# Attention in four steps a pair of heads, and a router's logits in four column strips

## What was changed

In attention the first two blocks of query rows of a pair become one step, so that a pair has four; their scores stand side by side in a bank, one masking product serves both, and the first block of v is multiplied once with 256 columns. The order within a step changes too: turned probabilities come first, the turns of q and k, the memory products and the turned results behind them. In the router the weights are padded to 32 columns, and the four products of a row group write four strips of 32 partitions (one for each 128 columns of x) instead of adding up in one place; the 128 x 512 result is turned back by full turns, and VectorE adds the four strips. Turned pieces of x go through four banks. ScalarE's 20 squares stand behind the router: four after the last product, sixteen after the exponential of the sorting. The tables of the first sorting no longer lie over x. In the diff, "..." marks lines left out.

```diff
-        wr = sb("wr", [P, KC, EW])
+        wr = sb("wr", [P, KC, P // KC])
...
-        xTr = t_flat[:, 0:2 * C].rearrange("p (a c) -> p a c", a=2)
-        lgT = pr[0:EW, 2 * C:4 * C].rearrange("p (a n) -> p a n", a=2)
-        sq = pr[:, 0:C]
+        xTr = [pr[:, 0:KC * C].rearrange("p (a c) -> p a c", a=KC), flat[:, 0:KC * C].rearrange("p (a c) -> p a c", a=KC)]
+        lgT = t_flat[:, 0:2 * C].rearrange("p (a n) -> p a n", a=2)
+        at1 = at0 + C + 2 * MAXUS[0] + 1
+        ones = pr[:, at1:at1 + P]
...
-        row_hot = [over_x[:, 0:J * n].rearrange("p (j u) -> p j u", j=J) for n in UNIT]
...
+        row_hot = [t_flat[:, 0:J * n0].rearrange("p (j u) -> p j u", j=J),
+                   over_x[:, 0:J * n1].rearrange("p (j u) -> p j u", j=J)]
+        at_least = [pr[:, 0:J * (m0 + 1)].rearrange("p (j u) -> p j u", j=J),
+                    over_x[:, J * n1:J * (n1 + m1 + 1)].rearrange("p (j u) -> p j u", j=J)]
+        in_unit = [pr[:, J * (m0 + 1):J * (2 * m0 + 1)].rearrange("p (j u) -> p j u", j=J),
+                   over_x[:, J * (n1 + m1 + 1):J * (n1 + 2 * m1 + 1)].rearrange("p (j u) -> p j u", j=J)]
+        unit_hot = [flat[:, 0:J * 2 * m0].rearrange("p (j t u) -> p j t u", j=J, t=2),
+                    over_x[:, J * (n1 + 2 * m1 + 1):J * (n1 + 4 * m1 + 1)].rearrange("p (j t u) -> p j t u", j=J, t=2)]
...
-        lgT_ps = [pS[0:EW, 512 * n:512 * n + GT * P] for n in range(2)]
-        lg_ps = pA[:, 0:J * EW].rearrange("p (j e) -> p j e", j=J)
+        xr_ps = ring + [out_ps]
+        sq = ring[1][:, 0:C]
+        lgT_ps = [pS[:, 512 * n:512 * n + GT * P] for n in range(2)]
+        lg_ps = pS[:, 1024:1024 + GT * P]
...
-        def prob_jobs(i):
-            if i < 2:
-                return [(None, 0, i + 1)]
-            if i < NT - 1:
-                return [(0, 0, i + 1), (1, 0, i + 1)]
-            return [(None, 0, NT - 1), (None, NT - 1, NT)]
...
+        NS = NT - 1
+        STEPS = NP * NS
+        ROWS = [(0, 1)] + [(i,) for i in range(2, NT)]
+        def prob_jobs(t):
+            if t < NS - 1:
+                blocks = [(i, kb) for i in ROWS[t] for kb in range(i + 1)]
+                return [(h, blocks) for h in range(2)]
+            return [(None, [(NT - 1, kb) for kb in range(NT - 1)]), (None, [(NT - 1, NT - 1)])]
+        PJ = 2 * NS
...
+            if 2 <= s < STEPS + 2:
+                p, t = divmod(s - 2, NS)
+                ring_jobs += [("prob", p, (t, j)) for j in range(2)]
...
-            if 2 <= s < STEPS + 2:
-                p, i = divmod(s - 2, NT)
-                ring_jobs += [("prob", p, (i, j)) for j in range(len(prob_jobs(i)))]
...
             for s in range(STEPS + 2):
+                if s >= 2:
+                    keep_probs(*divmod(s - 2, NS))
+                p, t = divmod(s, NS)
+                if p == NP:
+                    continue
+                act.wait_ge(maxed, s + 1)
+                if t < NS - 1:
+                    for h in range(2):
+                        for n, i in enumerate(ROWS[t]):
+                            at = prob_at[i] + h * KW[i]
+                            src = score_ps[s % 2][:, h, n * P:n * P + KW[i]]
+                            nc.scalar.activation(probs[:, at:at + KW[i]], src, ACT.Exp,
+                                                 bias=nmax[:, p % 2, i, h:h + 1],
+                                                 accum_out=den[:, p % 2, i, h:h + 1]).then_inc(exped, 1)
+                else:
...
+            def square_rows(j0, j1):
+                for j in range(j0, j1):
+                    if j >= 1:
+                        act.wait_ge(r_squared, j)
+                    nc.scalar.activation(sq, x[:, j, :], ACT.Square, accum_out=lg2[:, j, E:E + 1]).then_inc(r_squared, 1)
             for l in range(2):
                 if l == 0:
-                    for m in range(0, G * KC, 2):
-                        act.wait_ge(r_turned, m + 1)
-                        nc.scalar.copy(xTr[:, 0, :], pT_ps[0][:, :]).then_inc(r_kept_act, 1)
-                        for j in range(m, m + 2):
-                            if j >= 1:
-                                act.wait_ge(r_squared, j)
-                            nc.scalar.activation(sq, x[:, j, :], ACT.Square, accum_out=lg2[:, j, E:E + 1]).then_inc(r_squared, 1)
+                    for g in range(G):
+                        if g >= 2:
+                            act.wait_ge(r_columns, g - 1)
+                        for c in range(0, KC, 2):
+                            act.wait_ge(r_turned, g * KC + c + 1)
+                            nc.scalar.copy(xTr[g % 2][:, c, :], xr_ps[c][:, :]).then_inc(r_kept_act, 1)
+                    act.wait_ge(r_columns, G)
+                    square_rows(0, 4)
...
+                if l == 0:
+                    square_rows(4, J)
...
-                if i == 1 and p:
-                    keep_out(p - 1, False)
                 if turns_at(s) is not None:
                     keep_turned(turns_at(s))
-                if i == 2 and p:
+                if t == 1 and p:
+                    keep_out(p - 1, False)
+                if mem_at(s) is not None:
+                    keep_memory(mem_at(s))
+                if t == 2 and p:
                     scale_local(p - 1)
                     keep_out(p - 1, True)
-                if mem_at(s) is not None:
-                    keep_memory(mem_at(s))
-                if i == 4 and p + 1 < NP:
+                if out_at(s) is not None:
+                    keep_local(out_at(s))
+                if t == 3 and p + 1 < NP:
                     make_phi(p + 1)
...
-                    for g in range(G):
-                        for c in range(1, KC, 2):
-                            dve.wait_ge(r_turned, g * KC + c + 1)
-                            nc.vector.tensor_copy(xTr[:, 1, :], pT_ps[1][:, 0:512]).then_inc(r_kept_dve, 1)
-                        dve.wait_ge(r_columns, g + 1)
-                        nc.vector.tensor_copy(lgT[:, g % 2, :], lgT_ps[g % 2]).then_inc(r_columns_kept, 1)
-                    dve.wait_ge(r_logits, 1)
-                    rlink(nc.vector.tensor_copy(lg[:, :, :], lg_ps[:, :, 0:E]))
-                    rlink(nc.vector.tensor_scalar(tmpj[:, :], lg_ps[:, :, E], 0.0, None, ALU.is_gt))
+                    def fold_columns(g):
+                        dve.wait_ge(r_columns_done, g + 1)
+                        nc.vector.tensor_reduce(lgr[:, g * GT:(g + 1) * GT, :],
+                                                lg_ps.rearrange("p (t c e) -> p t e c", t=GT, c=KC)[:, :, 0:EW, :],
+                                                X, ALU.add).then_inc(r_folded, 1)
+                    for g in range(G + 1):
+                        if g < G:
+                            if g >= 2:
+                                dve.wait_ge(r_columns, g - 1)
+                            for c in range(1, KC, 2):
+                                dve.wait_ge(r_turned, g * KC + c + 1)
+                                nc.vector.tensor_copy(xTr[g % 2][:, c, :], xr_ps[c][:, :]).then_inc(r_kept_dve, 1)
+                        if g >= 1:
+                            dve.wait_ge(r_columns, g)
+                            nc.vector.tensor_copy(lgT[:, (g - 1) % 2, :], lgT_ps[(g - 1) % 2]).then_inc(r_columns_kept, 1)
+                        if g >= 2:
+                            fold_columns(g - 2)
+                    fold_columns(G - 1)
+                    dve.wait_ge(r_folded, G)
+                    rlink(nc.vector.tensor_scalar(tmpj[:, :], lgr[:, :, E], 0.0, None, ALU.is_gt))
                     rlink(nc.vector.tensor_tensor(mask[:, :], tmpj[:, :], valid[:, :], ALU.mult))
-                    nc.vector.tensor_copy(lg2[:, :, 0:E], lg_ps[:, :, E + 1:EW]).then_inc(lg2_made, 1)
+                    rlink(nc.vector.tensor_copy(lg[:, :, :], lgr[:, :, 0:E]))
...
-                if l == 0:
+                if l == 1:
                     dve.wait_ge(x_stored, X_STORES)
...
+                for n, i in enumerate(ROWS[t]):
+                    for h in range(2):
+                        d = slice(h * D, (h + 1) * D)
+                        nc.tensor.matmul(dst[:, h, n * P:n * P + KW[i]], qT[p % 2][d, i * P:(i + 1) * P], kT[p % 2][d, 0:KW[i]],
+                                         start=n == 0, stop=False)
                 for h in range(2):
-                    d = slice(h * D, (h + 1) * D)
-                    nc.tensor.matmul(dst[:, h, 0:KW[i]], qT[p % 2][d, i * P:(i + 1) * P], kT[p % 2][d, 0:KW[i]],
-                                     start=True, stop=False)
-                for h in range(2):
-                    last = nc.tensor.matmul(dst[:, h, i * P:(i + 1) * P], identb[:, :], causal[:, :], start=False, stop=True)
+                    if t == 0:
+                        last = nc.tensor.matmul(dst[:, h, :].rearrange("p (a k) -> p a k", a=2)[:, :, 0:P], identb[:, :],
+                                                causal[:, :].unsqueeze(1).to_broadcast([P, 2, P]), start=False, stop=True)
```

(189 more changed lines are left out.)

50 lines of the change are left out of this document (20 added, 30 removed).

## The program it belongs to

```python
# q, k, v: (B=4, H=8, S=576, D=64); M_prev: (B, H, D, D); z_prev: (B, H, D); beta: (H,)
scores = q @ k.T / sqrt(D), masked above the diagonal
a = exp(scores - scores.max(-1)); a /= a.sum(-1) + 1e-9
q_p = where(q > 0, q, exp(q) - 1) + 1
mem = (q_p @ M_prev) / (q_p @ z_prev + 1e-6)
g = 1 / (1 + exp(-beta))
x = g * mem + (1 - g) * (a @ v)                    # laid out as (N=2304, D=512)

# first layer: w_gate (512, 8), w1 (8, 512, 1024), w2 (8, 1024, 512)
do = x @ w_skip > 0
p = softmax(x[do] @ w_gate); e = argmax(p)
x[do] += p[e] * (relu(x[do] @ w1[e]) @ w2[e])

# second layer: expert_emb (8, 512)
xn = x / (norm(x) + 1e-6); en = expert_emb / (norm(expert_emb) + 1e-6)
p = softmax(xn @ en.T / tau); e = argmax(p)
out = p[e] * (relu(x @ w1[e]) @ w2[e])
```

## Where the time went without the edit

| stretch of the span (us) | TensorE busy (us) | VectorE | ScalarE | granted clock |
|---|---|---|---|---|
| 100 to 200 (attention) | 99.53 | 70.79 | 64.02 | 1.00 |
| 200 to 280 | 75.17 | 42.13 | 45.47 | 0.96 |
| 280 to 300 | 14.25 | 9.63 | 6.13 | 0.90 |
| 300 to 320 (sorting) | 5.53 | 10.97 | 0.37 | 0.67 |

### Profiler output for the unedited kernel

One profiled execution on the slowest core, in us unless ns is written; L12 is line 12 of the kernel. 1 busy time (PEld: TensorE's weight loads), 2 busy tenths in 40 slices (PEclk: granted clock), 3 DMA queues, 4 the chain that ended last, 5 costly groups with the idle time before them and its releaser, 6 DMA issues.

```text
span 804.7 us, 13986 instructions
## 1 busy us (share of the span) xinstructions
PE 712.5 (89%) x5110; PEld 493.9 (61%) x5111; DVE 266.4 (33%) x694; ACT 259.8 (32%) x711; POOL 139.8 (17%) x144
## 2 busy tenths in 40 slices
PE   5999999999997963988791379999999999999994
PEld 3666666666665322655561366777867768677681
DVE  4677677677673254132222700000000010000000
ACT  3766666666653620322231011111111111111110
POOL 3112221221211021122232011111111111111111
PEclk9999999999998986899996569999999999999998
DMA  6445555555312400489944501110157820110100
GB/s 128 99 129 154 153 152 150 151 158 147 114 48 70 169 5 2 154 326 389 382 141 130 203 27 39 39 32 24 36 216 282 327 83 32 33 35 24 39 26 13
DMA packets 103435, 97.77 MB, mean 121 GB/s; under 512 B 71577, under 2 KB 76249, under 8 KB 103393
## 3 DMA queue, kind: packets, MB, share of 16 engines
q1 hardware_dynamic: 96640, 86.62, 33.0%
q0 software_dynamic: 5344, 10.55, 4.2%
q10 hardware_dynamic: 1408, 0.04, 0.1%
HBM read 89.78 MB, written 11.90 MB: 126 GB/s over the span
## 4 chain that ended last, share of the span: by engine, by line
PE 82%; DMA 8%; DVE 4%; issue 3%; SPq 1%; POOL 0%; ACT 0%; DVEq 0%; POOLq 0%
PE out_ps L1305 18%; PE pS L1292 15%; PE out_ps L1153 7%; PE pS L1097 6%; PE ring L1292 5%; PE ring L1127 5%; DMA probs<-x_mid,next_ids 4%; PE out_ps L1336 3%; PE pS L1113 3%; PE pS L1235 2%; PE ring L1164 2%; PE ring L1263 2%; PE ring L1079 2%; PE pS L1101 2%; PE pS L1258 2%
## 5 line engine op out<-in xcount | busy, mean ns | idle before, releaser
L1305 PE MATMUL out_ps<-w,probs 128*128 128x512 f32 x352 | 154.7, 592 | 0.0
L1292 PEld LDWEIGHTS pS<-probs,w 128*128 128x128 f32 x1056 | 123.3, 195 | 11.4 <-issue 10.0
L1292 PE MATMUL pS<-probs,w 128*128 128x128 f32 x1056 | 123.5, 278 | 1.0 <-ACT probs L714 1.0
L1305 PEld LDWEIGHTS out_ps<-w,probs 128*128 128x128 f32 x352 | 65.2, 190 | 73.7 <-issue 73.7
L750 ACT ACTIVATE probs<-pS 128x256 f32<-128x256 f32 x66 | 25.3, 384 | 235.6 <-PE pS L1292 235.6
L656 ACT COPY pT<-ring 128x512 f32<-128x512 f32 (+3 forms) x128 | 59.8, 493 | 68.3 <-PE ring L1127 56.0
L1055 DVE TENSOR_SCALAR pT<-out_ps,this_gate 128x512 f32<-128x512 f32 x22 | 16.5, 751 | 188.9 <-PE out_ps L1305 188.9
L682 ACT ACTIVATE probs<-pS,nmax 128x128 f32<-128x128 f32 (+3 forms) x128 | 66.5, 528 | 2.3 <-DVE nmax L867 2.3
L867 DVE TENSOR_REDUCE nmax<-pS 128x2 f32<-128x256 f32 (+1 forms) x64 | 52.6, 822 | 40.8 <-PE pS L1101 40.8
L576 POOL DMA_INDIRECT probs<-x_mid,next_ids x34 | 34.9, 1025 | 174.5 <-PE ring L1263 138.2
L1153 PE MATMUL out_ps<-pT,w 128*64 128x128 f32 (+2 forms) x960 | 64.2, 265 | 0.8 <-DVE w L857 0.8
(11 more groups left out here) (194 smaller groups left out, 847.0 us busy)
## 6 DMA issues: line engine op xcount, KB each, us to landing
w<-in_moe_w_dram SPq DMA_DIRECT2D x128, 512.0 KB, 7.4
w<-in_q_dram SPq DMA_DIRECT2D x32, 128.0 KB, 2.4
w<-in_k_dram SPq DMA_DIRECT2D x32, 128.0 KB, 2.4
w<-in_v_dram SPq DMA_DIRECT2D x32, 128.0 KB, 2.5
x_mid<-x SPq DMA_DIRECT2D x8, 512.0 KB, 3.3
probs<-x_mid,next_ids POOLq DMA_INDIRECT x34, 3.3
w<-in_q_dram SPq DMA_DIRECT2D x16, 32.0 KB, 2.4
w<-in_k_dram SPq DMA_DIRECT2D x16, 32.0 KB, 2.4
```

What stands on the lines that cost most here:

```text
L1292: last = nc.tensor.matmul(h_ps[f // 2][:, f % 2 * U:(f % 2 + 1) * U], w1_sb[n][:, c, f * P:(f + 1) * P], xT[:, c, :], start=c == 0, stop=c ...
L1305: last = nc.tensor.matmul(y_ps[:, :], hT[:, f, :], w2_sb[n][:, f, :], start=f == 0, stop=f == FC - 1)
```

## A guess before measuring

The prediction took TensorE to bound both attention and the router. From 809.1 us it subtracted 11 for the router and 6 for attention, giving 792 us, with a range from 785 to 801.

## Timing with the edit

The edit saved 2.8% of the run time.

The kernel after takes 786.36 us (median of 4 runs, 782.88 to 788.42) where the kernel before takes 808.43 us in the same comparison: a ratio of 0.9721, with a 95% interval of 0.9699 to 0.9744, so 22 us less. The profiled execution has a span of 781.1 us.

The account below looks back on a forecast made before the run.

Parts of the forecast that it names:

- my sum: Whole kernel: 809.1 us less 11 in the router and 6 in attention, giving 792 us.
- the overlap of four column strips: Router products: four strips should quarter the time, with a fixed part, to 1.2 us a group instead of 3.84.
- The turns of x: Router: turns kept at four times 0.59 us, within a group forecast at 4.15 us instead of 6.55.
- What is given back behind the router: Behind the last product: about 0.8 us for wider turn and strip sum, at most 1 us of fetch wait.
- the net 11 us: Router: the saving left from 12 us in five groups after what is added behind the last product.
- the 12: Router: five groups at 4.15 us instead of 6.55 save 12 us.
- the term: Attention: one step fewer saves about 0.4 us a pair, 6 us in 16 pairs.
- the fixed parts of the groups: Attention: one step fewer saves fixed parts of scores, values and turns, together about 0.4 us a pair.
- a short wait: Attention: the ring's new order may make TensorE wait briefly and take back part of the saving; no size given.
- the fixed part of the scores: Attention scores: 0.49 us for 128 columns and 0.70 for 256, so 0.28 is fixed.
- The way to a slower kernel: Router strips do not overlap; attention waits 1.3 us a pair for memory products' banks: 826 us; chance of slower 0.04.

## Afterwards

### Why the prediction was right

I forecast 792 us, with a range from 785 to 801, and 93% for faster; the kernel takes 786.4 us. Side, range and both places of the gain hold, but the gain is 22 us and not 17. The two spans of the profiled executions differ by 23.6 us. Of these attention gives 10.8 where my sum had 6, and the router, with what is given back behind it, 13.4 where it had 11; 0.6 us are lost in the rest.

- **The main cause in the router, and about half of the whole gain, is the overlap of four column strips; it was forecast and holds.** I expected the four products of a row group to take 1.2 us instead of 3.84. They take 1.00. With the four products put back into one strip, and everything else as after, they take 3.55 us and the kernel 798.2 us instead of 786.4. By the ratios to the kernel before (0.9847 and 0.9721) that is 10 us, by the medians 12, by the trace 2.56 us in each of 5 groups, 12.8: about half of the gain. The four products became faster by a factor of 3.6. The Trainium skill, in "TensorEngine Tiling (Array Packing)", section Overview, gives a speedup of up to 4 times for a dimension of at most 32, and this case's trace agrees with it, with 3.55 to 1.00 us.
- **The turns of x were mis-sized.** I took four times 0.59 us for a group, as before. They take 1.75 us: sixteen turns in a row cost 0.11 us each, where four between two products cost 0.15 each. The products in one strip show the same in small, 0.89 us each without turns between them and 0.96 with them. So a group takes 3.33 us and not 4.15, which is 4.1 us in five groups. Of the 0.82 us between 4.15 and 3.33, 0.61 are the turns and 0.20 the products. From the first turn to the last product the router went from 34.4 to 18.4 us, 16.1 less, where I had 12.
- **What is given back behind the router was put at up to 1.8 us and is 2.7.** I named 0.8 us for the wider turn back and the sum of the strips and at most 1 for the fetch, but the net 11 us in the sum takes only about 1 of these from the 12; with all of them it would have been 10.2. From the router's last product to the sorting's first the kernel after takes 0.66 us more. The fetch of the first unit, now behind the stores that wait for ScalarE's squares, leaves 2.04 us after the table instead of 1.00, as forecast. Not forecast: the 40 products of the sorting took 5.89 us at a mean granted clock of 0.55 instead of 4.90 at 0.66, 1.0 us. In the three kernels with the old router they took 4.68 to 4.90 us, in the four with the new one 5.51 to 6.24 (one profile each), so this looks like a cost of the new router and not like chance; its cause is open.
- **The squares were not the point.** With the squares back in the router the kernel takes 787.2 us, the same as after within the noise. The router's end comes 1.2 us later and the fetch waits 1.05 us less.
- **Attention: the term was too small, and the step that missed is that the new order could only cost time.** I gave the whole saving, 0.4 us a pair, to the fixed parts of the groups that the merged step saves, and to the order a short wait that might take part of it back. A pair went from 14.96 to 14.36 us. With five steps and only the new order it takes 14.64 us, and that kernel is 6.7 us faster than before (ratio 0.9917); with four steps and the old order it takes 15.67 us, because TensorE waits 1.09 us a pair for the bank of the memory products, and almost the whole gain of the change is gone (806.7 us). So the order gives 0.32 us a pair and the merged step 0.28 on top of it, and without the order the merged step makes attention slower: in four steps the order is worth 1.31 us a pair. The fixed parts are there, and larger than forecast: against five steps in the new order, the merged step saves from start to start 0.21 us in the scores of the first two blocks, 0.16 in their values, and 0.26 in other groups, 0.63 in all. The short wait came as well: the turns of q and k wait for ScalarE's copy and take 0.35 us more. I had read the fixed part of the scores as 0.28 us from durations (0.49 and 0.70) that hold an overlap with the next group; from start to start (0.42 and 0.64) it is 0.21.
- **The halves add up.** The new attention with the old router takes 798.7 us (ratio 0.9868), 10.7 us less than before, and the router half gives the other 12. As the kernel with one strip takes 798.2 us, all of these 12 hang on the overlap: the batches of turns gain about 3 us, and as much is given back behind the router.

The way to a slower kernel that I named, no overlap and a wait of 1.3 us a pair for the memory products' bank, did not come, but the second part was near: the wait appears, with 1.09 us, as soon as the old order meets the merged step.

### What to carry to other kernels

Where a matrix product uses few columns of weights and TensorE bounds the stage, put the parts of its sum into separate column strips and add them afterwards: four products of 512 columns fell from 3.55 to 1.00 us, for a wider turn back (0.59 instead of 0.35) and a sum of 0.43 us on an engine that had room. Keep turns together in one batch and products in another, instead of changing between them for each piece. When steps of a pipeline are merged, look again at the ring of buffers and at which job waits for which bank: the same merged step was worth 0.28 us a pair in one order of jobs and cost 0.71 in the other.

### What the runs showed of the hardware that I had not expected

- The cost of a small group of TensorE instructions depends on its neighbours, on both sides. The same two turns of probabilities took 0.22 us from start to start between a mask product and the turns of q and k, 0.31 between a mask product and the values, and 0.35 between the turns of q and k and the values. Over a pair such differences came to 0.32 us (14.96 to 14.64) with no wait for another engine in the chain. The mechanism was not isolated.
- After four-fold overlap TensorE was still the engine that bounds the router: a group of 3.33 us held 1.75 us of turns, and VectorE's three copies of 0.69 us and a sum of 0.43 filled 2.5 us of it. The Trainium skill, in "TensorEngine Tiling (Array Packing)", section Performance Considerations, warns that the copies out of PSUM can become the limit after such a speedup and advises to use both ScalarE and VectorE; this kernel uses both, and its trace shows VectorE busy for 2.5 of 3.33 us, so the limit is not reached. With four squares a group added to ScalarE, that engine needed 3.69 us for a group; with four banks TensorE kept its 3.33 us and waited only in the last group, 0.84 us.
- The 40 products of the sorting begin after 10.9 us in which TensorE did nothing, in every kernel here, at a granted clock of 0.50, the lower of its two levels (1.2 GHz). What they then take goes with the router ahead of them. With the old router they took 4.90 us (kernel before, mean granted clock 0.66), 4.68 (attention half alone, 0.70) and 4.71 (five steps in the new order, 0.69); with the new one 5.89 (kernel after, 0.55), 5.88 (four steps in the old order, 0.55), 5.51 (squares back in the router, 0.59) and 6.24 (one strip, 0.52). That is one profile each. What in the new router makes the clock rise later was not isolated.
